# Experts in units of 32 rows over four column tiles of TensorE, their outputs moved half by ScalarE and half by VectorE

**Profile.** How to read it: one execution, slowest core, us unless ns; L and a number is a source line. 1 busy time by engine, 2 the same in 40 slices (tenths; PEclk the granted TensorE clock), 3 DMA queues, 4 the chain that set the end, 5 groups by cost and what they waited for, 6 DMA issues and landing times.

```text
span 952.5 us, 23043 instructions
## 1 busy us (share of the span) xinstructions
PE 925.1 (97%) x10101; PEld 622.2 (65%) x10101; DVE 450.6 (47%) x1077; ACT 161.0 (17%) x331; POOL 104.9 (11%) x137
## 2 busy tenths in 40 slices
PE   5989999999999999999999999999999999999995
PEld 4955665665666666566666655665555687788874
DVE  8968655765768567626744772221112121121111
ACT  3221211221121131022102211210110121111110
POOL 2010100101011010101011000001001222222221
PEclk9999999999999999999999999999999999999998
DMA  8830022004100500330050001003900125542300
GB/s 351 339 118 0 28 79 89 27 3 150 43 2 10 184 3 1 61 133 2 1 174 20 2 1 51 2 2 64 382 2 18 54 94 199 202 162 60 137 27 29
DMA packets 30300, 78.77 MB, mean 83 GB/s; under 512 B 4072, under 2 KB 20120, under 8 KB 29312
## 3 DMA queue, kind: packets, MB, share of 16 engines
q1 hardware_dynamic: 20112, 61.46, 18.5%
q10 hardware_dynamic: 6912, 9.55, 2.9%
q0 software_dynamic: 3184, 6.39, 2.3%
HBM read 65.34 MB, written 13.00 MB: 82 GB/s over the span
## 4 chain that ended last, share of the span: by engine, by line
PE 93%; DVE 4%; DMA 1%; issue 1%; ACT 0%; SPq 0%; POOL 0%; POOLq 0%; DVEq 0%
PE ps L1133 21%; PE ps L1120 20%; PE ps L1109 20%; PE ps L1187 10%; PE ps L1199 9%; PE ps L1021 2%; PE ps L958 2%; PE ps L1035 1%; PE ps L1050 1%; PE ps L1063 1%; PE ps L991 1%; PE ps L1003 1%; DVE arena L665 1%; DVE arena L663 1%; PE ps L1172 1%; PE ps L1093 1%
## 5 line engine op out<-in xcount | busy, mean ns | idle before, releaser
L1109 PE MATMUL ps<-xT,shared 128*128 128x384 f32 x576 | 203.9, 490 | 0.7 <-ACT xT L888 0.7
L1120 PE MATMUL ps<-xT,shared 128*128 128x384 f32 x576 | 204.5, 491 | 0.0
L1133 PE MATMUL ps<-wo,prod 128*128 128x393 f32 x576 | 199.8, 498 | 0.0
L718 DVE TENSOR_TENSOR prod<-sig,ps 128x384 f32<-128x384 f32 x96 | 53.1, 553 | 237.1 <-PE ps L1120 236.5
L1133 PEld LDWEIGHTS ps<-wo,prod 128*128 128x128 f32 x576 | 106.7, 190 | 74.4 <-issue 0.6
L1109 PEld LDWEIGHTS ps<-xT,shared 128*128 128x128 f32 x576 | 107.4, 190 | 72.1 <-issue 0.8
L1120 PEld LDWEIGHTS ps<-xT,shared 128*128 128x128 f32 x576 | 107.0, 190 | 70.2
L1187 PEld LDWEIGHTS ps<-xgT,arena 128*128 128x128 f32 x816 | 93.7, 192 | 5.1 <-ACT xgT L916 0.8
L1187 PE MATMUL ps<-xgT,arena 128*128 128x128 f32 x816 | 94.0, 275 | 0.6 <-ACT xgT L916 0.6
L893 ACT ACTIVATE sig<-ps 128x384 f32<-128x384 f32 x96 | 47.2, 491 | 279.4 <-PE ps L1109 279.4
L1199 PE MATMUL ps<-arena,tt 128*128 128x384 f32 x272 | 90.5, 486 | 0.0
(11 more groups left out here) (171 smaller groups left out, 683.4 us busy)
## 6 DMA issues: line engine op xcount, KB each, us to landing
arena<-in_moe_w SPq DMA_DIRECT2D x16, 1536.0 KB, 10.8
arena<-in_kq SPq DMA_DIRECT2D x7, 1536.0 KB, 9.8
x_scratch<-x ACTq DMA_DIRECT2D x24, 196.5 KB, 3.3
arena<-in_kn SPq DMA_DIRECT2D x8, 576.0 KB, 3.9
shared<-in_v SPq DMA_DIRECT2D x8, 576.0 KB, 11.5
arena<-in_kr SPq DMA_DIRECT2D x8, 576.0 KB, 5.8
out<-x ACTq DMA_DIRECT2D x24, 192.0 KB, 4.4
prod<-in_turned_moe_w_out SPq DMA_DIRECT2D x1, 2304.0 KB, 13.4
```

What stands on the lines that cost most here:

```text
L718: nc.vector.tensor_tensor(prod[:, f, :], sig[:, f % 2, :], ps_m[3 - f % 2][:, 0:CT], ALU.mult)\
L1109: last = nc.tensor.matmul(ps_m[f % 2][:, 0:CT], wg[:, a, f * P:(f + 1) * P], xT[:, a, :], start=(a == 0), stop=(a == KT - 1))
L1120: last = nc.tensor.matmul(ps_m[3 - f % 2][:, 0:CT], wv[:, a, f * P:(f + 1) * P], xT[:, a, :], start=(a == 0), stop=(a == KT - 1))
L1133: last = nc.tensor.matmul(ps_m[t][:, 0:XW], prod[:, a, t * P:(t + 1) * P], wo[:, a, :], start=(a == 0), stop=(a == NF - 1))
```

**Timings so far.**

| | us |
|---|---|
| median of 3 runs | 956.29 |
| lowest and highest run | 956.23, 956.91 |
| span of the profiled execution | 952.5 |
| TensorE matmuls busy | 925.1 (97%) |
| VectorE busy | 450.6 (47%) |
| ScalarE busy | 161.0 (17%) |
| GpSimd busy | 104.9 (11%) |
| share of the chain that ended last: PE | 93% |

**Computes.**

```python
def reference(...):
    x = attention(q, k, v, beta)          # delta rule over 768 steps, 32 heads of width 48
    x = (sigmoid(x @ w_gate) * (x @ w_val)) @ w_out          # 3072 rows, 384 -> 1536 -> 384
    # last part: the experts, 3072 rows of 384, E = 8 experts, hidden width 1024
    do_compute = (x @ w_skip) > 0
    out = x.copy()
    xc = x[do_compute]
    logits = xc @ moe2_w_gate
    e_idx = argmax(logits, axis=1)
    probs = softmax(logits)
    gate_w = probs[arange(len(xc)), e_idx]
    for e in range(8):
        mask = e_idx == e
        h = maximum(xc[mask] @ w1[e], 0.0)                   # 384 -> 1024
        y[mask] = gate_w[mask, None] * (h @ w2[e])           # 1024 -> 384
    out[do_compute] = xc + y
    return out
```

**Patch.** Each expert's list is cut into units of 32 rows, at least two for each expert, and the last expert's number of units is rounded up so that the total is a multiple of four. Four units (a "quad") share one gather of 128 rows, one gate, one final operation and one scatter. The rows of a unit are turned by VectorE's 32x32 transposes into a ring of four places. Both layers hold the unit's 32 columns of input as weights in each of four column tiles of TensorE, and each column tile moves another quarter of the weights' columns: 256 of w1, 96 of w2. The hidden values come out as rows; ScalarE applies the ReLU and VectorE turns them with a transpose of 128x256. Within the loop TensorE runs the first layer of unit u+1 ahead of the second layer of unit u. The unit's four output pieces of 32x96 lie on different partitions of one bank; ScalarE and VectorE each move two to the rows of `yb`. The rows kept for the residual are copied by GpSimd in place of VectorE. The host lays out w1 and w2 so that their rows stand in the order in which the transposes leave them.

```diff
-    MAXT = NT + E - 1 + 2
+    NU = N // H2
+    MAXU = NU + 2 * E
+    MAXQ = MAXU // 4
...
+    FQ, DQ = g_["FE"] // 4, DM // 4
+    ring = sb("ring", [P, 4, KT * H2])
+    xuT = sb("xuT", [P, KT * H2])
+    hr = sig[:, 1, 0:FQ]
+    hT = tt[:].rearrange("p n t -> p (n t)")[:, 0:FQ]
+    yb = sb("yb", [P, DM])
...
GpSimd:
+        def keep_rows(t, nth):
+            pool.wait_ge(x_in, 16 * nth)
+            nc.gpsimd.tensor_copy(xres[:, bass.ds(t, 1), :].rearrange("p o d -> p (o d)"), xg[:]).then_inc(x_kept, 1)
...
+        with pool.Fori(0, n) as j:
+            keep_rows(j + 1, j + 2)
+            pool.wait_ge(ring_ready, 4 * j + 8)
+            pool.wait_ge(x_kept, j + 2)
+            gather(j + 2)
...
VectorE:
+        link(nc.vector.tensor_scalar(nunit_i[:], counts[:, NT, :], H2 - 1.0, None, ALU.add))
+        link(nc.vector.tensor_scalar(nunit_i[:], nunit_i[:], H2.bit_length() - 1, None, ALU.logical_shift_right))
+        link(nc.vector.tensor_scalar(nunit[:], nunit_i[:], 2.0, None, ALU.max))
...
+        def split(s):
+            own_rows = slice(H2 * s, H2 * (s + 1))
+            for k in range(4):
+                last = nc.vector.transpose(ring[H2 * k:H2 * (k + 1), s, :], xg[own_rows, DQ * k:DQ * (k + 1)])
+            last.then_inc(ring_ready, 1)
+
+        def turn_hidden(nth):
+            dve.wait_ge(h_act, nth)
+            nc.vector.transpose(hT, hr).then_inc(ht_ready, 1)
+
+        dve.wait_ge(x_in, 16)
+        for s in range(4):
+            split(s)
+        turn_hidden(1)
...
+        with dve.Fori(0, n) as j:
+            for s in range(4):
+                if s == 0:
+                    dve.wait_ge(x_in, 16 * j + 32)
+                if s < 2:
+                    for other in (2 * s, 2 * s + 1):
+                        dve.wait_ge(xu_ready, 4 * j + other + 1)
+                        split(other)
+                dve.wait_ge(ey_done, 4 * j + s + 1)
+                turn_hidden(4 * j + s + 2)
+                if s == 0:
+                    dve.wait_ge(ey_used, j + 1)
+                for k in range(2, 4):
+                    last = nc.vector.tensor_copy(yb[H2 * s:H2 * (s + 1), DQ * k:DQ * (k + 1)],
+                                                 ps_y[H2 * k:H2 * (k + 1), 0:DQ])
+                last.then_inc(ey_half, 1)
...
+            nc.vector.scalar_tensor_tensor(
+                out=yv, in0=yb[:], scalar=gate[:, 0:1], in1=mine_j[:, 0:DM], op0=ALU.mult, op1=ALU.add)\
+                .then_inc(ey_used, 1)
...
ScalarE:
+        def take_rows(u, s):
+            act.wait_ge(ring_ready, u + 1)
+            nc.scalar.activation(xuT[:], ring[:, s, :], ACT.Copy).then_inc(xu_ready, 1)
+
+        def relu():
+            nc.scalar.activation(hr, ps_h, ACT.Relu).then_inc(h_act, 1)
...
+            for s in range(4):
+                u = 4 * j + s
+                act.wait_ge(h_done, u + 2)
+                take_rows(u + 2, (s + 2) % 4)
+                act.wait_ge(ht_ready, u + 1)
+                relu()
...
+                act.wait_ge(ey_done, u + 1)
...
+                for k in range(2):
+                    last = nc.scalar.activation(yb[H2 * s:H2 * (s + 1), DQ * k:DQ * (k + 1)],
+                                                ps_y[H2 * k:H2 * (k + 1), 0:DQ], ACT.Copy)
+                last.then_inc(ey_left, 1)
...
TensorE:
+        def first_layer(ws):
+            for a in range(KT):
+                for k in range(4):
+                    last = nc.tensor.matmul(ps_h[H2 * k:H2 * (k + 1), :], xuT[:, a * H2:(a + 1) * H2],
+                                            w1[:, ws, a, k * FQ:(k + 1) * FQ], start=(a == 0), stop=(a == KT - 1))
+            last.then_inc(h_done, 1)
+
+        def second_layer(ws):
+            for f in range(FT):
+                for k in range(4):
+                    last = nc.tensor.matmul(ps_y[H2 * k:H2 * (k + 1), 0:DQ], hT[:, f * H2:(f + 1) * H2],
+                                            w2[:, ws, f, k * DQ:(k + 1) * DQ], start=(f == 0), stop=(f == FT - 1))
+            last.then_inc(ey_done, 1)
...
+            with pe.Fori(start, end - 1) as u:
+                pe.wait_ge(xu_ready, u + 2)
+                pe.wait_ge(h_act, u + 1)
+                first_layer(ws)
+                pe.wait_ge(ht_ready, u + 1)
+                pe.wait_ge(ey_left, u + 1)
+                pe.wait_ge(ey_half, u + 1)
+                second_layer(ws)
```

More of the change, by code:

```diff
@@ L153, in build @@
     E = wgt_d.shape[1]
-    FE = w1_d.shape[2]
+    FE = w1_d.shape[3]
     CT = JU * C
@@ L167, in build @@
     x2_d = nc.dram_tensor("x2_scratch", (N + 1, XW), F32, kind="Internal").ap()
-    lists_d = nc.dram_tensor("lists", (E * N, 1), I32, kind="Internal").ap()
-    MAXT = NT + E - 1 + 2
+    NU = N // H2
+    LISTS = E * N + P * H2
+    lists_d = nc.dram_tensor("lists", (LISTS, 1), I32, kind="Internal").ap()
+    MAXU = NU + 2 * E
+    MAXQ = MAXU // 4
+    assert MAXU % 4 == 0 and MAXU <= P and MAXQ + 2 <= H2
     WS = 3
@@ L194, in program @@
                         "arena w1 w2 w_in_e").split())
-    (Q, D, DM, F, KT, NF, CT, TT, NT, R1, N, E, XW, WS, SLOT, FT, MAXT) = (
-        g_[n] for n in "Q D DM F KT NF CT TT NT R1 N E XW WS SLOT FT MAXT".split())
+    (Q, D, DM, F, KT, NF, CT, TT, NT, R1, N, E, XW, WS, SLOT, FT, NU, LISTS, MAXU, MAXQ) = (
+        g_[n] for n in "Q D DM F KT NF CT TT NT R1 N E XW WS SLOT FT NU LISTS MAXU MAXQ".split())
     def sb(name, shape, dt=F32):
@@ L222, in program @@
     y1 = shared[:, 2 * KT * F + 2 * NS * D:].rearrange("p (n t) -> p n t", n=NS)
-    xres = shared[:, 0:MAXT * XW].rearrange("p (m w) -> p m w", m=MAXT)
+    xres = shared[:, 0:(MAXQ + 1) * XW].rearrange("p (m w) -> p m w", m=MAXQ + 1)
     kq = carve(0, 2 * JU * G2 * HH * 2 * C).rearrange("p (b j g h a t) -> p b j g h a t", b=2, j=JU, g=G2, h=HH, a=2)
@@ L280, in program @@
     slot = sb("slot", [P, NT], I32)
[L282 to L286, removed]
+    unit = sb("unit", [P, 1])
+    nunit_i = sb("nunit_i", [P, E], I32)
+    nunit = sb("nunit", [P, E])
     ends = sb("ends", [P, E])
-    starts = sb("starts", [P, E])
     endi = sb("endi", [P, E], I32)
-    mine = sb("mine", [P, E])
-    mine2 = sb("mine2", [P, E])
+    quads = sb("quads", [P, 1], I32)
+    left_out = sb("left_out", [P, E])
+    behind = sb("behind", [P, E])
     rowf = sb("rowf", [P, 1])
     row = sb("row", [P, 1], I32)
-    tile_ids = sb("tile_ids", [P, P], I32)
-    tile_idf = sb("tile_idf", [P, P])
-    ids = sb("ids", [P, P], I32)
+    unit_ids = sb("unit_ids", [P, H2], I32)
+    unit_idf = sb("unit_idf", [P, H2])
+    ids = sb("ids", [P, H2], I32)
     idx_g = sb("idx_g", [P, 1], I32)
@@ L303, in program @@
     gate = sb("gate", [P, 1])
-    xgT = sb("xgT", [P, KT, P])
-    hT = tt[:].rearrange("p n t -> p (n t)")[:, 0:FT * P].rearrange("p (f c) -> p f c", f=FT)
+    FQ, DQ = g_["FE"] // 4, DM // 4
[4 more added lines that the diff above has]
+    yb = sb("yb", [P, DM])
     yv = sig[:, 0, :]
@@ L310, in program @@
     ps_m = [ps[:, 4 + i] for i in range(4)]
-    ps_h = [ps[:, i] for i in range(4)]
+    ps_h = ps[:, 0, 0:FQ]
     ps_y = ps[:, 4]
@@ L344, in program @@
     listed = sem("listed")
-    tile_consts = sem("tile_consts")
-    rows_ready = sem("rows_ready"); idf_ready = sem("idf_ready")
-    ids_turned = sem("ids_turned");
+    unit_consts = sem("unit_consts")
+    rows_ready = sem("rows_ready"); bounds_ready = sem("bounds_ready"); idf_ready = sem("idf_ready")
+    ids_turned = sem("ids_turned")
     gate_step = sem("gate_step"); max_ready = sem("max_ready"); sum_ready = sem("sum_ready")
-    idx_ready = sem("idx_ready"); x_in = sem("xg_in"); x_kept = sem("x_kept"); x_turned = sem("x_turned")
-    xg_ready = sem("xg_ready"); h_done = sem("h_done"); h_act = sem("h_act"); h_dve = sem("h_dve")
-    ey_done = sem("ey_done"); ey_used = sem("ey_used"); scattered = sem("scattered")
+    idx_ready = sem("idx_ready"); x_in = sem("xg_in"); x_kept = sem("x_kept"); ring_ready = sem("ring_ready")
+    xu_ready = sem("xu_ready"); h_done = sem("h_done"); h_act = sem("h_act"); ht_ready = sem("ht_ready")
+    ey_done = sem("ey_done"); ey_left = sem("ey_left"); ey_half = sem("ey_half"); ey_used = sem("ey_used"); scattered = sem("scattered")
     order = program_order(Q, NF, TT, KT)
@@ L392, in bound, with count_of_quads @@
     def bound(eng, e):
-        return eng.value_load(endi[0:1, e:e + 1], min_val=1, max_val=MAXT - 2)
+        return eng.value_load(endi[0:1, e:e + 1], min_val=2 * (e + 1), max_val=MAXU)
+    def count_of_quads(eng):
+        return eng.value_load(quads[0:1, 0:1], min_val=E // 2, max_val=MAXQ)
     block = ctx.enter_context(nc.Block())
@@ L426, in root @@
             nc.gpsimd.tensor_tensor(length[:], sq[:], half[:].to_broadcast([P, NS]), ALU.pow).then_inc(root_ready, 1)
-        every = sig[:].rearrange("p f c -> p (f c)")[:, 0:E * NT].bitcast(I32)
+        every = sig[:].rearrange("p f c -> p (f c)")[:, 0:LISTS // P].bitcast(I32)
         nc.gpsimd.memset(every, N).then_inc(mask_step, 1)
@@ L446, in _ @@
```

(168 more changed lines are left out.)

**Effect.** Change in run time: -0.38%.

| | before | after |
|---|---|---|
| median of 8 runs, us | 956.26 | 953.03 |
| lowest and highest, us | 954.53, 958.94 | 951.41, 954.51 |
| span of the profiled execution, us | 952.5 | 951.2 |
| first layer's first matmul to second layer's last, us | 757.85 to 942.53 = 184.7 | 759.75 to 940.56 = 180.8 |

The ratio after to before is 0.9962, with a 95% interval of 0.9951 to 0.9974. The kernel became faster by 0.4%, 3 to 4 us, where 14 us were forecast. The end of the last row of the table is the start of the last second layer plus its length: 937.20 + 5.33 before, 939.03 + 1.53 after. The two profiled executions differ by 1.3 us; executions of one kernel differ by more than that, so the experts' stretch is compared by its own length. It shrank by 3.9 us but also began 1.9 us later, so its last matmul ended 2.0 us earlier (940.56 for 942.53).

What follows compares the result with a forecast made beforehand. The prediction took the experts as TensorE-bound at 184.5 us: 13.5 quads of 12.4 us are 167 us, plus a 3 us longer start, 170, so 14 us less and 942 us, 8 times in 10 between 928 and 957.

Steps and rivals of the forecast that it cites:

- the term for waits: On each quad, TensorE waiting for VectorE's splits and, once, the final operation ahead: 0.5 to 1.2 us.
- Number of units: Experts: some 1555 computed rows estimated from indirect-transfer bytes, so about 53 units of 32, 13 or 14 quads.
- TensorE's cost of a unit: Both layers of one unit on TensorE: 2.6 to 3.0 us, a quad 10.4 to 12.
- the float32 record in a column tile: TensorE: a 384-column record in one of four column tiles costs 88 ns, a full-width one 333 ns.
- the floor of small records: Second layer's 64 records of 96 columns: small tiles show a 19.4 ns floor, so 1.3 to 1.6 us.
- Side by side of four column tiles: TensorE: four column tiles run side by side, judged from records of 88 ns against 333 ns full-width.
- VectorE's turn and pieces: Behind each second layer: turning 128x256 some 0.5 us, moving two pieces 0.4 us; with semaphores about 1.2 us.
- The splits: VectorE in two of four units: eight transposes of 0.2 us each.
- The start: Opening of the experts: 3 us longer, since sixteen transposes stand before the first hidden values are turned.
- The way the forecast gave for a slower kernel: Every engine wait exposed, VectorE paces 3.4 us a unit, 14 quads take 190 us: 965 us; slower had chance 0.13.

**Why the prediction was wrong.**

The main cause of the measured outcome: splitting the experts into units of 32 rows took 30.2 us of busy time off TensorE (184.7 to 154.5 us in the experts' stretch), and 26.3 us came back as idle time, 23.4 of them ended by VectorE. In each quad of four units, VectorE ran eight row transposes, 2.25 us in a block, twice, ahead of the turn of the hidden values for which the second layer waits. A kernel with a second buffer for the gathered rows had a ratio to before of 0.9909. With the row transposes of one unit done in each unit, in place of those of two units at a time in the first two units of a quad, and all else kept, the ratio was 0.9715, 18.6 us less, and the idle time that VectorE ended ahead of the second layer was 3.0 us in place of 19.6.

The step that failed is the term for waits. It had VectorE's blocks of transposes too short (1.6 us for a measured 2.25), so a quad waited 1.9 us where 0.5 to 1.2 were put, and it had no waits for gathered rows, which cost 5.3 us. From the experts' stretch of before, 184.5 us, the forecast was a stretch of 170 us; measured were 182.7, the 180.8 us of the stretch and the 1.9 us by which it began later. Of these 12 us, 9 are the dearer quads (0.7 us each in 13), 5 the waits for rows, 1 the start and 3 the smaller losses below; 6 us go off, since the sum had half a quad too many. That half quad was luck and hid part of the miss.

Point by point:

- *Number of units.* The forecast took 53 units, 13 or 14 quads, from the bytes of the indirect transfers, and put 13.5 into the sum. It was 52 units, 13 quads. The estimate was near, and the half quad too many made the sum 6.2 us longer.
- *TensorE's cost of a unit.* Forecast 2.6 to 3.0 us, from the float32 record in a column tile and the floor of small records. Measured about 2.8 us, wherever nothing was waited for. Right.
- *Side by side of four column tiles.* Right: 64 records of 96 columns took 1.44 us from the first one's start to that of the next layer (857.01 to 858.45), 22 ns each.
- *VectorE's turn and pieces.* Forecast 0.5 and 0.4 us; measured 0.45 and 0.53. Right in sum.
- *The splits (the row transposes), the term that failed first.* Eight transposes were put at 0.2 us each, 1.6 us together, and measured 2.25. A transpose of 1024 columns, 1.92 us, cut in proportion gives 0.18 us for 96 columns. Measured, one of 32x96 took 270 ns where one of 128x256, with 2.7 times the columns, took 445. A straight line through the two, an estimate, leaves some 165 ns that do not depend on the columns, more than half of a small one. The Trainium skill ("VectorE: DVE Perf Modes", the section on the TRN2 errata) says that an operation on SBUF pays a fixed latency once for each instruction, so many small tiles pay it each time; the trace agrees.
- *The waits on a quad, the term that cost most.* The forecast named this mechanism, the splits and the final operation ahead of the turn, but gave it 0.5 to 1.2 us a quad. It was 1.9 us: 4.19 + 3.34 us for two gaps of 2.8. The long splits explain it. By the forecast's own prices the two gaps are 0.6 + 1.6 + 1.2 = 3.4 us with the final operation and 1.6 + 1.2 = 2.8 us without; with 0.65 us more of transposes in each they are 4.05 and 3.45, against 4.19 and 3.34 measured. A quad was put at 12.4 us and took 13.1.
- *Waits for gathered rows, missing.* The sum had no term for them. With one buffer for gathered rows the next gather starts half a quad late; two of 13 quads waited, one of them for a gather that took 8.3 us behind a weight load. With the half clock behind them they cost about 5 us, which a second buffer for the rows gave back (ratio to before 0.9909 against 0.9962).
- *The start.* Forecast 3 us. The first first layer began 1.9 us later than before (759.75 for 757.85), and the first second layer came 4.75 us behind it where two first layers at pace take 2.8: some 3.9 us. Nearly right, though not for the forecast's reason alone: the two opening first layers took 2.46 and 1.81 us for the usual 1.50, at a granted clock of 0.64 (759.7 to 764.5 us).

Together, in the experts' stretch: 52 x 2.8 = 145.6, long gaps 25, waits for rows 5.3, start 2: 178 of the 180.8 us. Of the remaining 3 us, 1.2 is idle time ahead of the very last second layer, which has no first layer in front of it to cover its wait, and 1.1 are three gaps of 3.14 to 3.24 us in place of 2.8, in which the expert changes. The rest was not followed.

The way the forecast gave for a slower kernel, VectorE setting a pace of 3.4 us in every unit, is near what happened in two of four units (4.19 and 3.34 us). The change's share of pieces worked against it too: with all four output pieces moved by ScalarE the kernel took 938.93 us against 957.37 for the kernel before (ratio 0.9811, where half and half has 0.9962). The Trainium skill ("TensorEngine Tiling (Array Packing)", PSUM Bottleneck) warns that tiling speeds up TensorE but not the copies out of PSUM, and advises to use both ScalarE and VectorE for them. The trace agrees with the warning: with the pieces off VectorE the long gaps fell from 4.19 and 3.34 us to 3.44 and 2.78. It does not agree with the advice: using ScalarE alone was 14 us faster here, where VectorE had 9.14 us of work a quad and ScalarE 4.89.

**What to carry to other kernels.**

When TensorE's work is cut into shorter pieces, look for the longest block of background work on the engine that feeds it, not at that engine's busy share: 9.1 us of work in 13.1 us looks like room, yet two blocks of 2.25 us ahead of an urgent 1 us cost 1.9 us a quad, and the same work in blocks of 1.1 us cost nearly nothing. Price small operations by rows of the same size; scaling down a large one leaves out its fixed part. A single buffer that was free early enough may not be so when its reader becomes the busier engine: ask when its refill can start, and how long it takes beside a load in flight.

**What the runs showed of the hardware that was not expected.**

- After 2.9 us without a matmul, the granted clock of the next 4.2 us was 0.61, and a first layer of 1.50 us took 2.86. In the first quad, 3.0 us of idleness was followed by a stretch at 0.77 (770.5 to 777.5 us), and the opening first layers, also behind 3.0 us without a matmul, ran at 0.64. The quad from 850.9 us, with a wait of 1.24 us in it, like each quad in the middle, ran at 1.00.
- An indirect gather of 128 rows that landed in 3.2 us at the median took 8.3 us with a weight load of 3 MB issued 1.7 us ahead of it. In the four kernels of the experiments the slowest gather took 8.1 to 8.6 us, each with such a load issued 0.4 to 2.2 us ahead of it.
- Float32 records of 96 columns over four column tiles started 22 ns apart with their weight loads between them (110 ns each, overlapped).
